# Two tiles in turn in a first product, and the work at three phase turns re-ordered

### What does this kernel compute?

```python
# attention with keys and values pooled by 8; q, k, v are (8, 8, 576, 64)
k_p = k.reshape(B, H, Sp, pool, D).mean(axis=3)
v_p = v.reshape(B, H, Sp, pool, D).mean(axis=3)
attn = softmax(scale * q @ k_p.T)          # per batch and head
x = (attn @ v_p) as (4608 tokens, 512)
# first layer: w_in (512, 2048), w_out (2048, 512)
h = x @ w_in
g = where(h >= 1, h, where(h <= -1, 0.0, (h + 1) ** 2 / 4))
x = g @ w_out
# second layer, weights of the same shapes
g = maximum(x @ w_in, 0.0) ** 2
out = g @ w_out
```

### What does the change do?

In the second layer's first product, product i of tile n and of tile n + 1 follow each other, where before tile n had all its seven before tile n + 1; p1, u2 and u3 have two buffers each, and the evictions of both tiles are grouped. Places of weight tiles, forms, blocks and rings in SBUF are new, some waits with them. At the first turn the loads of g and of forms 4 to 6 are spread, a part per slot, from 22 slots ahead of the end; forms load in quarters; the sums of T1 and T3 are made before those of T2. At the second turn weights 1 to 5 are loaded earlier, and w_high and w_low of tiles 0 to 3 have other spots. At the third turn g loads, forms 0 to 2, four blocks and eight T sums are taken inside the last super of the first product.

```diff
 # SyncE, first turn
-                if g == SLOTS - 14:
-                    sp.wait_ge(x_ready, PAIRS)
+                n = g - SLOTS + 22
+                if n == 0:
+                    sp.wait_ge(s_full, PAIRS)
+                    sp.wait_ge(k_pooled, KPAIRS)
+                    sp.wait_ge(v_pooled, KPAIRS)
                     sp.wait_ge(su_out, 16 * SUMS)
-                    load_b(0, "11")
-                    load_b(0, "12")
-                    load_b(0, "22")
-                for f in range(4, 7):
-                    if g == SLOTS - 11 + 4 * (f - 4):
-                        sp.wait_ge(h_full, SLOTS - NF + 4 * (f - 3))
-                        load_form(0, f)
+                if n == 8:
+                    sp.wait_ge(h_full, SLOTS - NF)
+                if 0 <= n < 12:
+                    load_b_part(0, ("11", "12", "22")[n // 4], n % 4)
+                elif 12 <= n < 20:
+                    f = n // 4 + 1
+                    sp.wait_ge(h_full, SLOTS - NF + 4 * (f - 3))
+                    load_form(0, f, n % 4)
+                elif 20 <= n < 22:
+                    sp.wait_ge(h_full, SLOTS - 4)
+                    load_form(0, 6, 2 * n - 40)
+                    load_form(0, 6, 2 * n - 39)
...
 # SyncE, second turn, in store_out
-                    if n == 4:
-                        load_w(1)
+                    if n == 2:
+                        load_w(1)
+                        load_w(2)
+                    if n == 4:
+                        load_w(3)
+                    if n == 6:
+                        load_w(4)
+                        load_w(5)
...
 # SyncE, third turn, in pairs(n)
+                    sp.wait_ge(product_done, j_used(p))
+                    if p:
+                        load_b(SUPERS, {2: "11", 4: "12", 6: "22"}[p])
+                    for f in {0: (0, 1), 2: (2,), 4: (), 6: (3,)}[p]:
+                        for i in range(4):
+                            load_form(1, f, i)
...
 # TensorE
-            for n in range(JPS):
-                pair(n)
-            pe.wait_ge(r11_made, JPS)
-            pe.wait_ge(c21_made, JPS - 1)
-            pe.wait_ge(c12_made, JPS - 1)
+            for n in range(0, JPS, 2):
+                for i in range(7):
+                    for m in (n, n + 1):
+                        tile_ready(i, m)
+                        product(i, m)
             second_product(1)
...
 # ScalarE, ahead of the second turn
-                if n == 167:
-                    w_high(0)
-                if n == 169:
-                    w_high(1)
+                for p, at_unit in enumerate((165, 166, 168, 171)):
+                    if n == at_unit:
+                        w_high(p)
...
 # ScalarE, block_high of the second layer's first seven
+                    act.wait_ge(product_done, (j_used(0), j_used(0), j_used(4), j_used(4), x_done(7 * SUPERS - 2),
+                                               j_used(JP), j_used(JP))[r])
+                    if r == 5:
+                        for one in c_out[1] + c_out[0][3:]:
+                            act.wait_ge(one, 16 * JPS // 2)
...
 # VectorE
+            def pairs(n):
+                both = n, n + 1
+                aside(n, "A")
+                for m in both:
+                    made_u2(m)
+                aside(n, "B")
+                for m in both:
+                    made_c22(m)
+                if n // JP not in (0, SUPERS - 1):
+                    for m in both:
+                        c22_square(m)
+                aside(n, "C")
+                for m in both:
+                    made_c21(m)
+                aside(n, "D")
+                for m in both:
+                    made_c12(m)
+                for m in both:
+                    c12_square(m)
...
 # VectorE, aside in the last super
+                    for one in {"2D": (0,), "4A": (1,), "4D": (2,), "6A": (3,)}.get(at_, ()):
+                        block_low(ALL + one)
+                    for one in {"6B": (4, 5), "6C": (6, 7), "6D": (12, 13, 14, 15)}.get(at_, ()):
+                        block_sum(ALL + one)
```

More of the change, by code:

```diff
@@ L103, in attention_then_two_ffns @@
         f_raw = [forms(f"f_raw{n}_", [kib + 8 for kib in his[n]], F32) for n in range(2)]
-        quarters = (158, 170, 128, 140), (0, 28, 128, 140)
+        quarters = (158, 170, 128, 140), (128, 0, 140, 28)
         b_sb = [[at(f"b{n}_{i}", kib, [P, JP, H]) for i, kib in enumerate(quarters[n])] for n in range(2)]
-        rings = (182, 188, 194, 200, 206, 212, 48), (62, 68, 74, 56, 170, 176, 200.5)
+        rings = (182, 188, 194, 200, 206, 212, 48), (206.5, 212.5, 170, 176, 56, 194, 200.5)
         gf = [[at(f"gf{n}_{i}", kib, [P, 2, 2, H], F32R) for i, kib in enumerate(rings[n])] for n in range(2)]
[L108 to L111, removed]
+        p1_b = [[at(f"p1_b{n}_{m}", (54, 218.5)[n] + 1.5 * m, [P, H]) for m in range(2)] for n in range(2)]
+        u2_b = [[at(f"u2_b{n}_{m}", (57, 182)[n] + 1.5 * m, [P, H]) for m in range(2)] for n in range(2)]
+        u3_b = [[at(f"u3_b{n}_{m}", (60, 185)[n] + 1.5 * m, [P, H]) for m in range(2)] for n in range(2)]
+        outs = (220, 154, 155.5, 152.5, 218.5), (188, 189.5, 191, 192.5, 62)
         o_st = [[at(f"o_st{n}_{i}", kib, [P, H]) for i, kib in enumerate(outs[n])] for n in range(2)]
-        tiles = (112, 0, 14, 28, 126, 140, 42, 170)
+        tiles = (112, 126, 0, 170, 14, 140, 28, 42)
         w_hi = [at(f"w_hi{p}", kib, [P, 7, 2 * P], F32R) for p, kib in enumerate(tiles)]
@@ L135, in attention_then_two_ffns @@
         v_in = [sem(f"v_in{n}") for n in range(VRAW)]
-        wi_in = [sem(f"wi_in{j}") for j in range(NF)]
+        weight_in = [sem(f"weight_in{j}") for j in range(NF)]
         wi_hi_ready, wi_ready = sem("wi_hi_ready"), sem("wi_ready")
@@ L227, in unit, with form_in, sum_count @@
             return s // SUPERS, s, r // 4, r % 4
+        def form_in(layer, f, i):
+            n = 7 * layer + f
+            return weight_in[4 * (n % 4) + i], 16 * (n // 4 + 2)
+        def sum_count(n):
+            s, r = divmod(n, UNITS)
+            first = {1: 0, 3: 4, 2: 8, 4: 12} if s % SUPERS == 0 else {1: 0, 2: 4, 3: 8, 4: 12}
+            return 16 * s + first[r // 4] + r % 4 + 1
         def unit_source(n):
@@ L278, in store_sum, with load_form @@
                 sp.dma_start(s_dram[u // JP, u % JP], su_s[:, :, :]).then_inc(su_out, 16)
-            def load_form(layer, f):
+            def load_form(layer, f, i):
                 weight = (w_out1, w_out2)[layer]
@@ L287, in load_form, with load_b_part @@
                     src = s_dram[2 * layer, :, :, {1: 0, 2: 1, 3: 2, 5: 3}[f]]
-                sp.dma_start(f_raw[layer][f][:, :, :], src.rearrange("k p d -> p k d")).then_inc(f_in[f], 16)
-            def load_b(s, which):
+                sp.dma_start(f_raw[layer][f][:, 2 * i:2 * i + 2, :],
+                             src[2 * i:2 * i + 2].rearrange("k p d -> p k d")).then_inc(form_in(layer, f, i)[0], 16)
+            def load_b_part(s, which, i):
                 layer, r = divmod(s, SUPERS)
@@ L297, in load_b @@
                     sp.wait_ge(o, 16 * (r + 1) * (JP if layer == 0 else JP // 2))
-                for i in range(4):
[L299 to L303, removed]
+                if r:
+                    sp.wait_ge(gf_ready, (s - 1) * UNITS + 4 * source + i + 1)
+                sp.dma_start(b_sb[layer][n][:, 2 * i:2 * i + 2, :],
+                             g_dram[layer, r, blk, 2 * i:2 * i + 2].rearrange("k p t -> p k t"))\
+                    .then_inc(b_in[n][i], 16)
+            def load_b(s, which):
+                for i in range(4):
+                    load_b_part(s, which, i)
             def slot(g):
@@ L367, in load_w @@
                 last = ALL - UNITS
[L368 to L373, removed]
+                if p in (0, 1, 2, 3, 4, 6, 7):
+                    sp.wait_ge(m_done[1], {0: last + 16, 1: last + 16, 2: last + 20, 3: last + 22,
+                                           4: last + 24}.get(p, ALL))
+                if p in (1, 3, 5):
+                    sp.wait_ge(gf_ready, {1: last + 24, 3: last + 20, 5: ALL}[p])
                 if p == 5:
-                    for n, s in enumerate(o_out):
-                        sp.wait_ge(s, 16 * len(range(n, 8 * SUPERS, OUTS)))
-                if p == 6:
+                    sp.wait_ge(o_out[3], 16 * 9)
+                if p == 7:
                     sp.wait_ge(c21_taken, 2 * SUPERS)
-                    sp.wait_ge(c12_taken, 2 * SUPERS)
+                    sp.wait_ge(c22_taken, 2 * SUPERS)
                 sp.dma_start(w_raw[p][:, 0:3, :], w_in2[p][:, 0:3]).then_inc(w_in_[p], 16)
@@ L452, in _ @@
                 store_out(o)
-            load_w(2)
-            load_w(3)
-            for n in range(JPS):
-                pair(n)
-            for f in (5, 6):
-                sp.wait_ge(product_done, {5: j_used(7) + 3, 6: j_used(7) + 5}[f])
-                load_form(1, f)
+            for n in range(0, JPS, 2):
+                pairs(n)
```

(201 more changed lines are left out.)

223 lines of the change are left out of this document (95 added, 128 removed).

### What did one profiled run look like?

The page is one execution under the profiler, slowest core; times in us unless marked ns, Lnnn a source line. Parts: engine busy times, 40 slices in busy tenths (PEclk is TensorE's granted clock), DMA queues, the critical chain, the costliest instruction groups (busy, mean ns, idle before and its releaser), DMA issues.

```text
span 1671.2 us, 25000 instructions
## 1 busy us (share of the span) xinstructions
PE 1593.5 (95%) x9216; PEld 1566.2 (94%) x9216; DVE 1145.0 (69%) x1758; ACT 839.5 (50%) x1443; POOL 253.5 (15%) x358
## 2 busy tenths in 40 slices
PE   5799999999999899999999889999999889999999
PEld 4799999899999799999999789999999889999999
DVE  5566667666653687777878566666665778777875
ACT  3666667756664634434445454344455534444442
POOL 6625527816600000000000000000000000000000
PEclk9899999999999899999999999999999999999999
DMA  7257558657634552453343624424448353444241
GB/s 244 96 173 238 190 192 305 217 182 234 202 128 163 187 167 90 142 169 126 102 152 111 236 95 142 143 100 147 142 142 292 130 186 96 128 159 143 93 143 39
DMA packets 173786, 265.90 MB, mean 159 GB/s; under 512 B 14944, under 2 KB 152160, under 8 KB 173664
## 3 DMA queue, kind: packets, MB, share of 16 engines
q1 hardware_dynamic: 173664, 264.30, 47.3%
HBM read 157.29 MB, written 106.95 MB: 158 GB/s over the span
## 4 chain that ended last, share of the span: by engine, by line
PE 86%; DVE 4%; ACT 3%; issue 3%; DMA 2%; POOL 1%; SPq 1%; DVEq 0%; ACTq 0%; POOLq 0%
PE bank L721 41%; PE bank L631 21%; PE bank L742 18%; PE bank L598 2%; PE bank L608 1%; PE bank L609 1%; DVE b L1071 1%; ACT xf L865 1%; DVE gf L1078 1%; DVE u L1258 1%; DMA f_raw<-s_dram 1%; SPq L301 1%; DMA g_dram<-g_st 1%; DVE prob L1028 0%; PE bank L623 0%
## 5 line engine op out<-in xcount | busy, mean ns | idle before, releaser
L721 PE MATMUL bank<-gf,f_hi 128*128 128x384 f32 x2688 | 685.0, 335 | 9.6 <-DVE u_b L1088 4.6
L721 PEld LDWEIGHTS bank<-gf,f_hi 128*128 128x128 f32 x2688 | 486.6, 188 | 12.0 <-DVE u_b L1088 5.1
L721 PE MATMUL bank<-gf,f_lo 128*128 128x384 f32 x1344 | 450.1, 335 | 0.0
L836 ACT ACTIVATE gf<-b 128x768 fp32r<-128x768 f32 x336 | 278.9, 846 | 274.4 <-PE bank L721 171.5
L742 PE MATMUL bank<-xf,w_hi 128*128 128x384 f32 x1344 | 347.2, 339 | 27.6 <-DVE u L1258 21.9
L1078 DVE TENSOR_TENSOR gf<-b,gf 128x768 fp32r<-128x768 f32 x336 | 315.1, 954 | 52.0 <-ACT gf L836 52.0
L631 PE MATMUL bank<-x_hi,wi_hi 128*128 128x384 f32 x768 | 269.6, 351 | 12.0 <-DVE g_st L1154 7.8
L742 PEld LDWEIGHTS bank<-xf,w_hi 128*128 128x128 f32 x1344 | 244.2, 190 | 35.0 <-DVE u L1258 28.0
L631 PE MATMUL bank<-x_lo,wi_hi 128*128 128x384 f32 x768 | 260.3, 339 | 0.0
L631 PE MATMUL bank<-x_hi,wi_lo 128*128 128x384 f32 x768 | 259.9, 338 | 0.0
L721 PEld LDWEIGHTS bank<-gf,f_lo 128*128 128x128 f32 x1344 | 253.3, 188 | 0.0
(11 more groups left out here) (90 smaller groups left out, 1503.1 us busy)
## 6 DMA issues: line engine op xcount, KB each, us to landing
b<-g_dram SPq DMA_DIRECT2D x192, 384.0 KB, 4.4
g_dram<-g_st SPq DMA_DIRECT2D x192, 192.0 KB, 1.9
g_dram<-c_st SPq DMA_DIRECT2D x192, 192.0 KB, 2.0
s_dram<-su_s SPq DMA_DIRECT2D x24, 512.0 KB, 2.8
k_raw<-k SPq DMA_DIRECT2D x32, 288.0 KB, 3.5
q_sb<-q SPq DMA_DIRECT2D x48, 192.0 KB, 2.8
y_dram<-o_st SPq DMA_DIRECT2D x48, 192.0 KB, 1.9
x_raw<-y_dram SPq DMA_DIRECT2D x24, 384.0 KB, 4.8
```

The lines of the kernel that those rows point to most:

```text
L721: last = mm(dst[:, 0:H], w[:, 2 * i + kt, cols], x[:, half, kt, :], start=q_ < 3 and i == 0 and kt == 0 and h == 0, stop=q_ >= 4 and i == ...
L836: copy(gf[layer][r % GRING][:, 0], unit_source(n)[:, 2 * i:2 * i + 2, :], ACT.Copy).then_inc(gf_hi, 1)
```

### What were the times without the change?

| what | value |
|---|---|
| median of 3 | 1675.92 us |
| the profiled execution's own time | 1672.94 us |
| its span in the profile | 1671.2 us |
| TensorE matmul busy (9216) | 1593.5 us, 95% |
| VectorE busy | 1145.0 us, 69% |
| ScalarE busy | 839.5 us, 50% |
| mean DMA rate | 159 GB/s |
| chain that ended last | PE 86%, DVE 4%, ACT 3%, issue 3%, DMA 2% |

### What was predicted before the run?

TensorE was taken to bound the kernel. Removing 38.2 us of idle time plus 9 us of clock loss gave 47; less 4 for new waits, 43 saved: 1633 us, range 1624 to 1650.

### Did it help?

The kernel now needs 3.6% less time.

The changed kernel takes 1615.25 us (median of four, 1613.6 to 1615.38); the kernel before, run beside it, 1675.54 us (1674.03 to 1676.54). The ratio is 0.9639, 95% interval 0.9622 to 0.9655: 60.3 us faster.

What follows compares the result with a forecast made beforehand.

Steps and rivals of the forecast that it cites:

- The direction: Whole kernel: faster by over 0.2% with chance 0.94, within 0.2% 0.02, slower 0.04.
- the list of stops: TensorE's idle time: 10.0, 13.8 and 12.9 us at the three turns, 8.3 in the second layer's first product; 45.0 in all.
- the sum's deductions: Whole kernel: 6.8 of 45.0 us idle stays, 9 of 12.0 us clock loss returns, 4 us held back for new waits.
- the clock: At the three turns, matmuls hold 2.9, 5.0 and 4.1 us too much at granted clocks below full; 9 of 12.0 us return.
- 4 us of new waits: Whole kernel: 4 us held back for waits of the new order, since VectorE and ScalarE take their work in order.
- 3 us at the third turn: Third turn: 3 us of idle time stays, as block 5 waits for last stores and VectorE has blocks, forms and sums.
- The strongest way to slower: Side work ahead of evictions makes TensorE wait about 2 us in each of 24 double tiles, ending near 1681 us.
- The mechanism: Second layer's first product: two tiles alternate, so an eviction hides behind three other products; 1 us of 8.3 idle stays.

### Why the time fell by 60 us where 43 was forecast

**What made the kernel faster.** The change cut it from 1675.5 to 1615.3 us because TensorE hardly stops any more at the three phase turns and not at all in the second layer's first product. By the traces, whose spans differ by 57.8 us, 38.6 us lie in that product, 10.9 at the first turn, 8.1 at the third. The largest single cause is the place of side work, the splitting of tokens and weights into halves. VectorE's low half stood right behind ScalarE's high half and in front of u2, the eviction that TensorE's fourth product of a tile waits for. Moving nothing but VectorE's low halves one place later, in the kernel before, gave 25.9 us (1676.4 to 1650.5) and brought the four middle supers (stretches of eight tiles) to full rate. That it suffices for 25.9 us is shown; whether two tiles in turn would have hidden the same stops without it is not. The other 13 us of the product lie in its first and last super: with only the side work moved, 4.7 and 7.4 us were still lost there, behind loads of a weight and of a form that ended late and held ScalarE. There two tiles in turn give the slack: with the alternation alone undone the product took 12.6 us longer, 8.4 of them in the last super. With the weights alone loaded late again it took no longer. With both undone it took 19.1 us longer.

With the first turn alone put back (twelve loads of g in one burst, side work in its old slots) the kernel took 1626.7 us, 11.4 more, and a store of g took 9.5 us to land again; burst and slots were not told apart. With eight block sums at the third turn made late again it took 1618.0 us, and the stretch behind the product was 4.2 us longer, half of that turn's 8.1.

**The direction and the list of stops** were right. The forecast let 2.3 us stay at the first turn, 0.5 at the second, 1 in the product and 3 at the third; 1.8, 0, 0 and 1.1 stayed.

**The step that failed is the sum's deductions.** It took 6.8 us of idle time to stay, 3 of the turns' 12.0 us of stretched busy time (the clock) not to return, and 4 us of new waits, 13.8 us in all. Measured: 2.9 us of idle time stayed. Of the stretched time 1.9 us stayed: at the forecast's 0.174 us per matmul the three windows now hold 1.3, 0 and 0.6 us too much. New waits came to nothing: the longest wait of the changed kernel behind the first turn is 0.4 us. So 4.8 us had to be deducted, not 13.8.

The largest term of idle time, 3 us at the third turn, rested on block 5, which ScalarE can split only behind the product's last stores. That wait is there: ScalarE idles 4.9 us for a store, and the chain of waits of the kernel after runs through it:

```profile
1262.85 1.94 DMA g_dram<-c_st
1264.94 0.86 ACT gf L886
...
1295.71 0.48 DVE u_b L1172
1296.23 33.92 PE bank L762 x194
```

But it reaches TensorE only as waits of 1.0 us in all for VectorE's u_b. That the four blocks split ahead keep TensorE supplied meanwhile is my reading; no run took them away.

**The second miss is how lost time was counted.** The forecast took 8.3 us of idle time in the 290 us of the product and looked for stretched busy time at the turns alone. The same 290 us went from 1607 to 1675 matmuls; 68 more at 290/1675 = 0.173 us are 11.8 us, 3.5 more than the idle time. In the 346 us of the second product ahead of it, taken as running at full rate, 1985 matmuls became 1998, another 2.2 us; its first 12 matmuls behind the turn had taken 3.14 us, not 2.1. Idle time gone (42.1), stretched time at the turns gone (10.1) and these two terms make 57.9 us, and the spans differ by 57.8. The medians differ by 60.3, as the profiled execution of the kernel before, 1672.94 us, lies 2.6 us under its own median.

Each short stop costs more than its idle time shows. TensorE's timeline before, at such a stop:

```profile
1038.05 0.51 PE L742 MATMUL bank<-xf,w_hi 128*128 128x384 f32 x2
1038.40 0.34 PE L742 MATMUL bank<-xf,w_lo 128*128 128x384 f32 x1
1039.43 0.62 PE L742 MATMUL bank<-xf,w_hi 128*128 128x384 f32 x2 [0.70 <-DVE u L1258]
```

From 1038.40 to the next start is 1.03 us where 0.17 is the pace, so 0.86 us are lost, and the pair behind it takes 0.62 us and not 0.51: 0.97 us for an idle time of 0.70. The Trainium skill, "TensorE: Matmul & The Clock Gate", section "NX overlap — why back-to-back is faster than the latency suggests", says that the drain of one matmul runs under the next; the trace agrees, a matmul lasting 334 ns at a pace of 174 ns, and at this stop 0.16 us more passed from start to start than the idle time shows.

The weight-load column shows it better. In the four stretches with stops it was busy 32.03 + 58.36 + 277.49 + 50.05 = 417.9 of 473 us before, 55.1 us short; after the change 4.5 us are missing (40.87 + 75.00 + 290.00 + 62.67 = 468.5). So this column gained 50.6 us and the matmul column 42.1, where the spans differ by 57.8. The Trainium skill, "Perfetto Trace Analysis", section "Identifying the Most-Contended Engine", calls matmul busy time a poor measure of the room left and names the weight-load busy share, beside the FLOPs done, instead; this case's numbers, 42.1 and 50.6 of 57.8 us, agree.

**The mechanism was credited wrongly in the product.** The forecast said that two tiles in turn give an eviction three other products to hide behind. That pays at the two ends of the product, but in the middle supers it was not needed: with all products of a tile taken in one go again, 1320 matmuls ran in 230.04 us, within 1% of full rate. The stop there was a hand-over from ScalarE to VectorE in front of u2, which the trace before had shown (1.15 us of VectorE's idle, then 0.96 us of low half) and the forecast did not name.

**The strongest way to slower**, side work that makes TensorE wait about 2 us in each double tile, did not appear; the product has no wait of TensorE at all.

### What carries over to other kernels?

Where two engines share side work in their gaps, do not put the second engine's half right behind the first's and ahead of an operation that the bottleneck engine waits for; one place later gave 25.9 us here. Price a stop by matmuls per stretch or by weight-load busy time, not by matmul idle time. Spread large loads ahead of a store on which a short ring of buffers depends: with twelve of them in one burst such a store took 8.8 to 9.5 us, where the median store takes 1.9.

### What did the runs show of the hardware?

The granted clock did not show stops of 0.7 us: it stayed at 1.00 in the 290 us of the product before, with 8.3 us idle in all. Behind one wait of 1.8 us, at the end of the first turn, it came out both ways. In the changed kernel's profile it was 0.96 in the 43 us around it, with 229 matmuls; with nothing but the second turn's weights loaded later, which changes nothing up to there, it was 1.00 behind a wait of the same length, with 238:

```profile
526.00:569.00 43.00, 41.18 (x238) 40.86 (x237) 30.34 (x44) 29.17 (x52) 0.00 (x0) 1.00 0.78 241
```

Nine matmuls are 1.6 us, and the second product, which begins in this window, took 351.0 us in the one and 349.4 us in the other. So a difference of 2 us between two of these kernels need not come from the edit.

With the third turn's eight T sums made late and one wait of 3.4 us there, the clock was 0.92 in 42 us, where the changed kernel, with shorter waits, shows 1.00 (windows of the kernel with T sums late, then of the changed one):

```profile
1258.00:1300.00 42.00, 38.64 (x207) 38.32 (x206) 41.53 (x56) 25.55 (x38) 0.00 (x0) 0.92 0.53 171
```

```profile
1258.00:1300.00 42.00, 40.94 (x231) 39.67 (x230) 40.40 (x57) 26.39 (x41) 0.00 (x0) 1.00 0.59 190
```

The two differ by 24 matmuls, 4.2 us at full pace, for 2.3 us of idle time: this stop cost nearly its own length again. Longer ones cost less in proportion: before the change the three turns idled 10.0, 13.8 and 12.9 us and held 2.9, 5.0 and 4.1 us of stretched busy time.
